# Expert outputs through DRAM without padding, and the second feed-forward on nine dense tiles behind the experts

**Profile.** The page is one execution under the profiler, slowest core; times in us unless marked ns, Lnnn a source line. Parts: engine busy times, 40 slices in busy tenths (PEclk is TensorE's granted clock), DMA queues, the critical chain, the costliest instruction groups (busy, mean ns, idle before and its releaser), DMA issues.

```text
span 1060.4 us, 20900 instructions
## 1 busy us (share of the span) xinstructions
PE 920.4 (87%) x6119; PEld 789.2 (74%) x6119; DVE 743.3 (70%) x3272; ACT 559.9 (53%) x1305; POOL 349.1 (33%) x381
## 2 busy tenths in 40 slices
PE   5888888888888888888169999999999999999985
PEld 3776667776766676766169898989888888979874
DVE  5999999999999999999664544444353526253532
ACT  5989889888898898887032212122121214322211
POOL 4444455554446666663020111111111112431101
PEclk9999999999999999999569999999999999999997
DMA  3024222111422221100240010100000021210000
GB/s 109 25 62 140 62 62 62 38 39 48 140 62 61 62 61 39 36 15 14 85 136 24 11 33 11 32 20 23 20 23 20 23 74 48 99 32 24 11 11 8
DMA packets 47003, 50.38 MB, mean 48 GB/s; under 512 B 24385, under 2 KB 34625, under 8 KB 46914
## 3 DMA queue, kind: packets, MB, share of 16 engines
q1 hardware_dynamic: 43554, 38.06, 12.2%
q0 software_dynamic: 3360, 11.30, 3.3%
HBM read 76.99 MB, written 10.63 MB: 83 GB/s over the span
## 4 chain that ended last, share of the span: by engine, by line
PE 42%; DVE 3%; issue 2%; ACT 2%; POOL 1%; DVEq 0%; POOLq 0%; ACTq 0%
PE bank L1546 40%; PE bank L1605 1%; DVE ln_t_lo L1490 1%; ACT ln_t_hi L1380 1%; DVE y_t_lo L1419 0%; ACT w_hi L1344 0%; DVE stat L1457 0%; ACT y_t_hi L1351 0%; DVE e L1467 0%; PE bank L1559 0%; POOL stat L1315 0%; DVE x_in L1431 0%; DVE stat L1472 0%; POOL x_in L924 0%; DVE h_t_lo L1441 0%
## 5 line engine op out<-in xcount | busy, mean ns | idle before, releaser
L294 POOL TENSOR_TENSOR rests<-score,side 128x576 f32<-128x576 f32 x144 | 203.1, 1410 | 217.5 <-ACT side L354 217.5
L554 PE MATMUL bank<-v_sb,prob_t 128*128 128x146 f32 (+1 forms) x1440 | 231.1, 297 | 0.0
L431 DVE MAX8 cand<-score 128x8 f32<-128x82 f32 (+1 forms) x1008 | 219.3, 234 | 0.0
L554 PEld LDWEIGHTS bank<-v_sb,prob_t 128*128 128x128 f32 (+1 forms) x1440 | 194.2, 189 | 21.3
L537 PE MATMUL bank<-ident,prob 128*128 128x128 f32 x720 | 113.7, 285 | 74.1 <-DVE prob L475 72.8
L537 PEld LDWEIGHTS bank<-ident,prob 128*128 128x128 f32 x720 | 78.0, 142 | 124.2 <-DVE prob L475 124.0
L354 ACT ACTIVATE side<-score,bounds 128x576 f32<-128x576 f32 x144 | 111.8, 776 | 30.9 <-DVE bounds L470 30.9
L475 DVE SCALAR_TENSOR_TENSOR prob<-score,bounds,prob 128x576 f32<-128x576 f32 x144 | 115.4, 801 | 0.2
L525 PE MATMUL bank<-k_sb,q_sb 64*128 64x288 f32 (+1 forms) x576 | 112.5, 434 | 3.0 <-ACT score L346 3.0
L365 ACT ACTIVATE prob<-score,neg_max 128x576 f32<-128x576 f32 x144 | 109.5, 760 | 0.3 <-ACT neg_max L360 0.2
L447 DVE MAX8 top<-rests 128x8 f32<-128x576 f32 x144 | 107.1, 744 | 1.4 <-POOL rests L294 1.4
(11 more groups left out here) (188 smaller groups left out, 1827.2 us busy)
## 6 DMA issues: line engine op xcount, KB each, us to landing
raw<-w SPq DMA_DIRECT2D x21, 2048.0 KB
vg_sb<-v_g SPq DMA_DIRECT2D x16, 328.0 KB, 3.8
q_sb<-q_t SPq DMA_DIRECT2D x16, 320.0 KB, 2.9
x_rows<-x_all SPq DMA_DIRECT2D x16, 292.0 KB
k_sb<-k_t SPq DMA_DIRECT2D x16, 288.0 KB, 3.3
v_sb<-v SPq DMA_DIRECT2D x32, 128.0 KB, 2.3
raw<-w_in SPq DMA_DIRECT2D x1, 2048.0 KB, 9.8
raw<-w_out SPq DMA_DIRECT2D x1, 2048.0 KB, 9.8
```

The source lines that it names most:

```text
L294: pool.tensor_tensor(rests[:, s % 2, :], score[:, s % SB, :], side[:, s % 2, :], ALU.mult).then_inc(rested, 1)
L431: ins = dve.max(cand[:, sa % 2, 8 * n:8 * n + 8], score[:, sa % SB, CUTS[n]:CUTS[n + 1]])
L554: ins = pe.matmul(out_ps[s % 2], prob_t[0:k, s % 2, c, :], v_sb[s // NT][0:k, c, :], start=(c == 0), stop=(c == KC - 1))
```

**Starting point.**

- median of 3: 1060.62 us (1060.53 to 1062.01)
- the profiled execution: 1062.07 us, span 1060.4 us
- busy in the span: PE 87%, PE weight loads 74%, DVE 70%, ACT 53%, POOL 33%
- mean granted TensorE clock: 0.972

**Task.**

```python
x = attention(q, k, v)                             # (N=2304, D=512)
logits = x @ w_gate + modality_bias[modality_id]
e_idx, gate_w = argmax(logits), softmax(logits)[e_idx]
for e in range(8):                                 # each row through its expert
    mask = e_idx == e
    y[mask] = gate_w[mask, None] * (relu(x[mask] @ w1[e]) @ w2[e])
h = y @ w_in                                       # second feed-forward, F=1024
solu = h * softmax(h)
ln = (solu - mean(solu)) / sqrt(var(solu) + 1e-6) * g_ln
out = ln @ w_out                                   # (2304, 512)
```

**Change tried.** The experts' passes are parted from the second feed-forward. Each pass writes its expert outputs, with gates and row numbers, into DRAM tables at the tile's unpadded start, which later tiles overwrite where they had padding; the second feed-forward reads nine dense tiles back. The first two passes (`alone`) do expert work only; the next eight (`both`) do expert tile m and dense tile j = m - 2; `last_z` does the ninth dense tile by itself. In a pass, the transposes of the next tile's rows now stand ahead of the Y products. The starts of the tiles are computed on VectorE in the routing.

```diff
# stage_b, DVE, ahead of its wait for slots_done
+            chain(dve.tensor_scalar(ahead[:, :], last_t[:, :], float(2 - Z_TILES), None, ALU.add))
+            chain(dve.tensor_copy(g["ahead_i"][:, :], ahead[:, :]))
+            chain(dve.scalar_tensor_tensor(out=unused[:, :], in0=tiles[0:1, :], scalar=float(TILE), ...
+            chain(dve.tensor_tensor(slot_gap[:, :, :], slot_e[:, :, :], ...
+            chain(dve.tensor_reduce(start[:, :], slot_gap[:, :, :], AX.X, ALU.add))
+            chain(dve.scalar_tensor_tensor(out=start[:, :], in0=slot_no[0:1, 0:SLOT_T], scalar=float(TILE), ...
+            chain(dve.tensor_copy(g["start_i"][:, :], start[:, :]))
# stage_c
+        y_room = [e[:, u, D:F] for u in range(2)]
...
-        def passes(eng, body):
+        def passes(eng, alone, between, both, last_z):
...
+            with eng.Fori(0, ahead) as m:
+                alone(m)
+            between(ahead)
+            both(ahead, 0, False)
+            with eng.Fori(1, Z_TILES - 2) as j:
+                both(ahead + j, j, False)
+            both(end, Z_TILES - 2, True)
+            last_z(end)
# SP
+            def both(m, j, last):
+                store(m, LAST_Y if last else Y)
+                if not last:
+                    load_w1(m + 2)
+                stored(m)
+                for u in range(2):
+                    hold(sp, (act_out, 1), (ln_turned, j * 4 + u * 2 + 2))
+                    load_y(j + 1, u)
+                hold(sp, (act_out, 1), (z_max, j * 2 + 2))
+                load_row(j + 1, gate_row, gate_in, gate_back)
...
# DVE
+            def alone(m):
+                x_parts(lambda u: taken_up(X + u), base + X, DC)
+                for f in range(FC):
+                    h_part(lambda f: taken_up(HID + f), f, base + HID, PASS - O)
+                normalise_rows(m + 2)
...
# DVE, both(m, j, last)
                 hidden(7)
+                y_parts(j + 1, 0)
                 normalise(1)
-                result(0)
+                result(base + at, at, 0)
                 normalised_parts(1)
-                result(1)
+                y_parts(j + 1, 1)
+                result(base + at, at, 1)
                 if not last:
                     normalise_rows(m + 2)
# PE
+            def alone(m):
+                next_x(m)
+                y_products(m, Y)
+                next_hidden(m, range(FC), PASS - O)
+
+            def both(m, j, last):
...
+                if not last:
+                    next_x(m)
+                y_products(m, LAST_Y if last else Y)
+                hidden_rows(j, 0)
                 hidden_next(0, 1, 2, 3)
+                hidden_rows(j, 1)
                 hidden_next(4, 5)
+                turn_normalised(j, 0)
                 hidden_next(6, 7)
+                result(j, use, at, 0)
+                turn_normalised(j, 1)
+                result(j, use, at, 1)
+
+            def last_z(end):
...
+                for u in range(2):
+                    hidden_rows(j, u)
+                for u in range(2):
+                    turn_normalised(j, u)
+                    result(j, use, at, u)
```

More of the change, by code:

```diff
@@ L1001, in stage_b @@
         last_t = sb("last_t", [1, 1])
+        ahead = sb("ahead", [1, 1])
+        unused = sb("unused", [1, E])
+        slot_gap = sb("slot_gap", [1, SLOT_T, E])
+        start = sb("start", [1, SLOT_T])
         step = sem("step")
@@ L1224, in stage_c @@
         act_out, dve_out = sem("act_out"), sem("dve_out")
+        y_stored = [sem(f"y_stored{u}") for u in range(2)]
+        table_stored = sem("table_stored")
+        y_back = [sem(f"y_back{u}") for u in range(2)]
+        gate_back, ids_back = sem("gate_back"), sem("ids_back")
+        y_high, y_low = sem("y_high"), sem("y_low")
         z_done, z_max, e_done = sem("z_done"), sem("z_max"), sem("e_done")
@@ L1228, in stage_c @@
         ln_turned, ln_act, ln_dve = sem("ln_turned"), sem("ln_act"), sem("ln_dve")
-        ST = 16
-        X0, H0, START = 0, 2, 2 + FC
-        Y, X, HID, O, PASS = 0, DC, DC + 2, DC + 2 + FC, DC + 2 + FC + 2
+        ST = 15
         RING = len(turn_about)
-        assert PASS % RING == 0
+        X0, H0 = 0, 2
+        X, Y, HID, O = 0, 2, 2 + DC, 2 + DC + FC
+        PASS = START = O + 2
+        LAST_Y, LAST_O = 0, DC
+        assert PASS % RING == 0 and START >= H0 + FC
         def first_use(m):
@@ L1242, in stage_c @@
         block = ctx.enter_context(nc.Block())
-        def passes(eng, body):
[L1246 to L1250, removed]
+        def passes(eng, alone, between, both, last_z):
+            end = eng.value_load(g["last_i"][0:1, 0:1], min_val=Z_TILES - 1, max_val=MAX_T - 1)
+            ahead = eng.value_load(g["ahead_i"][0:1, 0:1], min_val=1, max_val=MAX_T + 1 - Z_TILES)
+            with eng.Fori(0, ahead) as m:
[6 more added lines that the diff above has]
+            last_z(end)
             return end
@@ new lines, in alone, with between @@
+            def alone(m):
+                store(m, Y)
+                load_w1(m + 2)
+                stored(m)
+                load_w2(m + 2)
+            def between(ahead):
+                for u in range(2):
+                    load_y(0, u)
+                load_row(0, gate_row, gate_in, gate_back)
+                load_row(0, token_row, ids_out, ids_back)
+            def both(m, j, last):
+                store(m, LAST_Y if last else Y)
+                if not last:
+                    load_w1(m + 2)
+                stored(m)
+                for u in range(2):
+                    hold(sp, (act_out, 1), (ln_turned, j * 4 + u * 2 + 2))
[3 more added lines that the diff above has]
+                if not last:
+                    load_w2(m + 2)
+                for u in range(2):
+                    hold(sp, (act_out, 1), (scattered[u], j * 16 + 16))
+                load_row(j + 1, token_row, ids_out, ids_back)
@@ L1274, in _ @@
                 sp.dma_start(w2_room[half], half_of(src, half)).then_inc(half_in[half], 16)
[L1276 to L1281, removed]
+            load_w1(1)
+            load_w2(1)
+            end = passes(sp, alone, between, both, lambda end: None)
             hold(sp, (w1_in, end * 16 + 32), (w2_in, end * 16 + 16))
@@ L1301, in low_parts, with next_rows, spread @@
                     pool.engine_nop().then_inc(split, 1)
[L1303 to L1308, removed]
+            def next_rows(m):
+                hold(pool, (filled, first_use(m) + X + 2), (x_got[0], m * 16 + 32), (x_got[1], m * 16 + 32))
+                gather(m + 2)
+            def spread(j):
                 for u in range(2):
-                    n = m * 2 + u
+                    n = j * 2 + u
                     s = stat[:, u, :]
@@ L1315, in body, with scatter @@
                     pool.tensor_tensor(s[:, 21:22], s[:, 20:21], minus_half[:, :], ALU.pow).then_inc(rstd_ready, 1)
-                if not last:
-                    low_parts(m + 2, w1_hl, w1_rounded, w1_split)
+            def scatter(j, done):
                 for u in range(2):
[L1320 to L1323, removed]
+                    hold(pool, (act_out, done + u + 1), (dve_out, done + u + 1), (ids_back, j * 16 + 16))
                     pool.indirect_dma_start(
@@ L1326, in body @@
                         in_=o[:, u, :], in_offset=None, bounds_check=N - 1, oob_is_err=False).then_inc(scattered[u], 16)
+            def alone(m):
+                next_rows(m)
+                low_parts(m + 1, w2_hl, w2_rounded, w2_split)
+                low_parts(m + 2, w1_hl, w1_rounded, w1_split)
+            def both(m, j, last):
+                if not last:
+                    next_rows(m)
+                    low_parts(m + 1, w2_hl, w2_rounded, w2_split)
+                spread(j)
+                if not last:
+                    low_parts(m + 2, w1_hl, w1_rounded, w1_split)
+                scatter(j, first_use(m) + (LAST_O if last else O))
+            def last_z(end):
+                spread(Z_TILES - 1)
+                scatter(Z_TILES - 1, first_use(end) + LAST_O + 2)
             pool.memset(minus_half[:, :], -0.5).then_inc(half_set, 1)
@@ L1333, in _ @@
             low_parts(1, w1_hl, w1_rounded, w1_split)
-            end = passes(pool, body)
+            end = passes(pool, alone, lambda ahead: None, both, last_z)
             for u in range(2):
-                hold(pool, (scattered[u], end * 16 + 16), (x_got[u], end * 16 + 32))
+                pool.wait_ge(scattered[u], Z_TILES * 16)
+                hold(pool, (x_got[u], end * 16 + 32))
         @block.scalar
@@ new lines, in y_copies, with y_parts, exp @@
+            def y_copies(use, at):
+                for c in range(DC):
+                    high_part(y_room[c // 2][:, c % 2 * TILE:(c % 2 + 1) * TILE], taken_up(at + c)[:, 0:TILE], use + c)
+            def y_parts(j, u):
+                act.wait_ge(y_back[u], j * 16 + 16)
+                act.activation(y_t[0][:, 2 * u:2 * u + 2, :].rearrange("p c t -> p (c t)"), y_room[u],
```

(233 more changed lines are left out.)

68 lines of the change are left out of this document (49 added, 19 removed).

**Forecast.** The prediction took stage_c to be bound by TensorE: minus 16 us of second feed-forward plus 27.5 us for boundaries and routing, about plus 11.5 us, gave 1072 us, 8 times in 10 between 1062 and 1091.

**After the run.** Run time went up by 2.6%.

| | before | after |
|---|---|---|
| median of 5 | 1061.87 us | 1089.67 us |
| range | 1060.53 to 1063.48 | 1086.98 to 1090.61 |
| ratio (95% interval) | | 1.0259 (1.0248 to 1.0270): slower |
| profiled span, mean granted TensorE clock | 1060.4 us, 0.972 | 1085.3 us, 0.959 |

A forecast was written before the change was run, and what follows sets the result against it.

The forecast's parts named there:

- The traffic through DRAM, the rival: Follow-ups' rival cause: tables, stores and reloads of y hold up ScalarE, VectorE or loads; no chance given.
- Eight boundaries: Starts of passes: TensorE stands still until VectorE has normalised the next rows; 2.8 us each, 22 us in all.
- the wake-up behind it: At a boundary, after normalising ends: TensorE's delay before starting, taking the 2.7 us chain to 2.8 us.
- The first boundary: First pass start waiting for normalised rows, where VectorE still splits weights: about 4 us, an estimate.
- the lower clock behind the new waits: TensorE after 2.8 us waits: possibly slowed in some passes, a few us more each; stretched the range, not summed.
- a second feed-forward that runs uncovered: Stage_c, dense tile without expert work beside it: 34.9 us from first matmul to last result; two after, one before.
- The routing's small operations: Routing on VectorE: seven small chained operations add an estimated 1.5 us.
- The stores and reloads of y: DRAM traffic in the passes: should hide behind products of 5.6 us, adding nothing to the sum.
- The gain that the change was made for: Stage_c: two covered second feed-forwards of 25.4 us fewer, one uncovered of 34.9 us more; about minus 16 us.

**Why the prediction was right in its mechanism and too small in its size.**

The prediction was 1072 us (1062 to 1091), slower with a chance of 0.87; the time was 1089.67 us, near the top of the range, and the ratio gives a loss of 27.5 us where the sum had plus 11.5.

The main cause is as predicted: the change puts TensorE's transposes of the next rows at the head of a pass, while VectorE normalises those rows at the very end of the pass before, behind its last result copy. Moving that normalising earlier in VectorE's order, and nothing else (ahead of the last copy, in the expert-only passes ahead of the hidden parts), took the changed kernel to 1060.87 us (0.9993 of before): taking away most of these waits and the lower clock behind them gave back 28 us, as much as the whole loss. With the old order of TensorE put back it was 1063.80 us; with the new order alone put into the kernel before, 1114.53 us. The traffic through DRAM, the rival, does not explain the loss.

Point by point:

- Eight boundaries (starts of passes) at 2.8 us, 22 us in all, were forecast from the chain of ScalarE's copy, VectorE's copy and the normalising; they measured 3.06 to 3.91 us, 25.6 in all. The chain took its 2.7 us; the wake-up behind it, priced at 0.1 us, took 0.35 us. The first boundary, estimated at 4 us, took 4.1 us net: from the first hidden matmul to the first Y matmul it is 20.3 us for 15.1, of which 1.1 us is transposes that stood elsewhere before.
- The step that failed: the lower clock behind the new waits was left out of the sum and only stretched the range ("if waits of 2.8 us are too, in some passes, each costs a few us more"), although the trace of before showed a wait of 3.21 us with the transposes behind it at 1.97 us for 1.03. It happened behind six of the nine waits and measured 10.6 us in the trace; with matmuls whose result nothing reads put into the waits the kernel took 1078.16 us, 10 us less by the ratios.
- A second term was mis-sized: a second feed-forward that runs uncovered, with no expert work beside it, was priced at 34.9 us from the kernel before's last pass; the change leaves two of them, and both got that price. The first of them takes 34.3 us in the trace, the ninth tile 38.8. That is other code, in which VectorE does the second half's softmax before the first half's low parts: TensorE waits 8.12 us there for 2.02. With the order of the other passes the kernel took 1084.59 us, 4 to 5 us less.
- The routing's small operations, estimated at 1.5 us, moved the first hidden matmul by 1.3 us (544.45 to 545.77).
- The stores and reloads of y were expected to hide, and none of TensorE's waits in the changed kernel's trace ends with one. With TensorE's old order put back, one did not hide: ScalarE waited 10.7 us for a store to land, and that pass took 54.9 us for 49.1.

3.6 us at the boundaries, 10 us of clock and 4 to 5 us in the last tile add up to 18, against the 16 us by which the forecast was short; against them, eight transposes at the head of a pass take 0.82 us where they took 1.10 behind the Y products, 2.5 us less over nine passes.

The gain that the change was made for, 16 us by the forecast, is in the trace and smaller: two covered second feed-forwards of 25.4 us and the uncovered one of 34.9 us are gone, and uncovered ones of 34.3 and 38.8 us have come, which is 12.6 us less. No measured time shows it as a gain, even without most of the waits between passes (0.9993, interval 0.9983 to 1.0002). The trace of the kernel with the rows normalised early shows what stands against it: a first wait of 5.41 us with 1.7 us of lower clock behind it, a wait of 3.58 us with 1.3 us of lower clock in the pass where the expert changes, waits of 0.72 us at both ends of the second expert-only pass, and 1.3 us of routing, about 15 us together. Only the last tile's order was tried by itself; that the others eat up the gain is argued from the trace.

**What to carry to other kernels.**

When a change reorders one engine's work, look at where its new first input stands in the order of the engine that makes it: work that was free at the end of a pass becomes a wait in every pass, and moving it forward on the engine that has idle time there can remove the wait without undoing the order. Price a new wait on TensorE with the clock behind it as a term of the sum, if any row shows a wait of that length followed by slow matmuls. Code for a last iteration is written anew: read its order too, rather than take its time from the loop it replaces.

**What the runs showed of the hardware.**

Five waits of 3.06 us, in which TensorE did nothing, did not all have the same end: behind three of them it went on at the lower clock of 1.2 GHz for part of the Y products (mean granted clock 0.87, 0.90 and 0.87), behind two at the full 2.4 GHz (granted 1.00). What decides between them these runs do not show. The Trainium skill (TensorE: Matmul & The Clock Gate, What's actually happening) says that a monitor gates the clock between 1.2 and 2.4 GHz by how busy the engine has been; the trace agrees, in that matmuls put into the waits brought every pass shown back to 1.00.

Around the change of expert, a VectorE operation of 0.68 us took 4.36 us while GpSimd split the weights; timeline of the kernel after, GpSimd and VectorE:

```profile
875.92 0.68 DVE L1588 TENSOR_TENSOR y_t_lo<-e,y_t_hi 128x512 fp32r<-128x512 f32 x1
...
877.30 9.41 POOL L1387 TENSOR_TENSOR w_lo<-raw,w_hi 128x4096 fp32r<-128x4096 f32 x1 [0.28 <-ACT w_hi L1447]
...
879.25 1.29 DVE L1646 TENSOR_TENSOR ln_t_lo<-bank,ln_t_hi 128x512 fp32r<-128x512 f32 x2 [0.28 <-ACT ln_t_hi L1485]
882.89 4.36 DVE L1588 TENSOR_TENSOR y_t_lo<-e,y_t_hi 128x512 fp32r<-128x512 f32 x1 [2.35 <-ACT y_t_hi L1471]
```

The low part of y is now made from two operands in SBUF; it ended at 887.25, behind GpSimd's end at 886.71, while the operation with one operand in PSUM (ln_t_lo) kept its 0.65 us each. It was 4.65 us with the Y products first and 4.60 us with the rows normalised early, each time under the same GpSimd operation. In the changed kernel the boundary behind it waited 3.91 us for 3.06; with the rows normalised early, the normalising came right behind it, and TensorE waited 3.58 us. The Trainium skill (SBUF — State Buffer, SBUF: two separate sides) says that a VectorE operation with two inputs in SBUF and a GpSimd operation that reads SBUF exclude each other for the whole instruction over a shared pair of ports; this trace agrees. Before, the low parts of y were made from PSUM at half the size, and all 40 of them took 0.42 us, but none of them fell under GpSimd's splitting, so that kernel is no test of it.
